# A long convolution by FFT: second-stage products in split one-pass form, one instruction for each complex product

**Profiler page.** One profiled execution on the slowest core, in us unless ns is written; L12 is line 12 of the kernel. 1 busy time (PEld: TensorE's weight loads), 2 busy tenths in 40 slices (PEclk: granted clock), 3 DMA queues, 4 the chain that ended last, 5 costly groups with the idle time before them and its releaser, 6 DMA issues.

```text
span 2203.4 us, 37642 instructions
## 1 busy us (share of the span) xinstructions
PE 2052.3 (93%) x11012; PEld 1694.7 (77%) x11012; DVE 1643.7 (75%) x3538; ACT 966.2 (44%) x1655; POOL 1307.1 (59%) x1554
## 2 busy tenths in 40 slices
PE   7999999999999894699999999988399999999996
PEld 5888888888888653488888888887378888888896
DVE  3888888888888659677777777766477777777785
ACT  2111111111111060367676676666256666666674
POOL 1999999999999630446666666544313333333342
PEclk8999999999999995699999999999699999999998
DMA  3111111111111144111111111112701111111110
GB/s 106 45 50 50 50 50 50 50 50 50 50 50 50 48 197 148 33 28 43 43 43 44 43 43 42 37 31 26 212 20 43 47 46 44 47 47 42 35 42 18
DMA packets 96260, 120.85 MB, mean 55 GB/s; under 512 B 14942, under 2 KB 83682, under 8 KB 95362
## 3 DMA queue, kind: packets, MB, share of 16 engines
q1 hardware_dynamic: 75330, 81.72, 12.7%
q0 software_dynamic: 18624, 36.51, 6.0%
q10 hardware_dynamic: 2176, 1.07, 0.2%
HBM read 82.42 MB, written 38.71 MB: 55 GB/s over the span
## 4 chain that ended last, share of the span: by engine, by line
PE 50%; DVE 2%; ACT 2%; issue 2%; SPq 1%; DMA 1%; POOL 1%; DVEq 0%; ACTq 0%; POOLq 0%
PE bank L1204 8%; PE bank L1206 8%; PE bank L1205 8%; PE bank L1539 7%; PE bank L1541 7%; PE bank L1540 7%; PE bank L1242 2%; PE bank L1199 1%; PE bank L1534 1%; SPq L1156 1%; PE bank L1576 1%; DVE w2s L1679 1%; ACT w2s L1604 1%; ACT ht L1615 1%; DMA w_next<-w2b 0%
## 5 line engine op out<-in xcount | busy, mean ns | idle before, releaser
L1522 POOL DMA_INDIRECT out<-orow,xg_b x194 | 194.9, 1005 | 423.9 <-DVE orow L1688 372.4
L1357 DVE SCALAR_TENSOR_TENSOR ht<-bank,ht 128x512 fp32r<-128x512 f32 x388 | 266.8, 688 | 163.7 <-ACT ht L1294 159.6
L1667 DVE SCALAR_TENSOR_TENSOR ht<-bank,ht 128x512 fp32r<-128x512 f32 x388 | 259.5, 687 | 151.4 <-ACT ht L1615 145.4
L1615 ACT ACTIVATE ht<-bank 128x512 fp32r<-128x512 f32 x388 | 229.0, 599 | 217.6 <-PE bank L1541 217.6
L1177 POOL DMA_INDIRECT regions<-srow,place_a x194 | 193.0, 995 | 209.7 <-DVE place_a L1448 164.6
L1294 ACT ACTIVATE ht<-bank 128x512 fp32r<-128x512 f32 x388 | 230.0, 593 | 174.5 <-PE bank L1206 174.2
L344 ACT ACTIVATE uparts<-us 128x540 fp32r<-128x540 f32 x64 | 41.9, 654 | 589.1 <-PE bank L373 482.6
L1167 POOL DMA_INDIRECT xg_a<-token_rows,pick x194 | 209.5, 1080 | 148.9 <-issue 148.9
L436 DVE TENSOR_TENSOR tmp<-bank,consts 90x512 f32<-90x512 f32 (+1 forms) x320 | 197.6, 618 | 50.3 <-POOL yb L520 37.1
L519 POOL TENSOR_TENSOR side<-tmp 90x256 f32<-90x256 f32 (+1 forms) x320 | 213.0, 666 | 17.7 <-DVE tmp L438 13.1
L520 POOL TENSOR_TENSOR side<-tmp 90x256 f32<-90x256 f32 (+1 forms) x320 | 212.8, 665 | 0.0
(11 more groups left out here) (235 smaller groups left out, 5410.4 us busy)
## 6 DMA issues: line engine op xcount, KB each, us to landing
us<-xc SPq DMA_DIRECT2D x64, 180.0 KB, 2.4
vs<-vc SPq DMA_DIRECT2D x64, 180.0 KB, 2.3
xe<-xc SPq DMA_DIRECT2D x64, 180.0 KB, 2.3
xg_b<-regions SPq DMA_DIRECT2D x41, 260.0 KB, 2.8
token_rows<-big SPq DMA_DIRECT2D x3, 2580.0 KB, 8.2
w_parts<-w1a SPq DMA_DIRECT2D x8, 512.0 KB, 7.3
w_whole<-w2a SPq DMA_DIRECT2D x8, 512.0 KB, 7.9
w_next<-w1b SPq DMA_DIRECT2D x8, 512.0 KB
```

The source lines that it names most:

```text
L1357: V.scalar_tensor_tensor(ht[:, 1, cols], bank[:, g % 4, :], 0.0, ht[:, 0, cols].bitcast(F32), ALU.max, ALU.subtract).then_inc(hid_lo, 1)
L1615: nc.scalar.activation(ht[:, 0, 512 * g:512 * g + 512], bank[:, g % 4, :], ACT.Relu).then_inc(hid_hi, 1)
L1667: V.scalar_tensor_tensor(ht[:, 1, cols], bank[:, g % 4, :], 0.0, ht[:, 0, cols].bitcast(F32), ALU.max, ALU.subtract).then_inc(hid_lo, 1)
```

**Old kernel.**

| what | value |
|---|---|
| median of three runs | 2205.13 us |
| profiled execution, own time / span | 2205.18 / 2203.4 us |
| busy over the span: TensorE, VectorE, ScalarE, GpSimd | 93%, 75%, 44%, 59% |
| busy of 610 us inside the convolution (90 to 700 us): TensorE, VectorE, ScalarE, GpSimd | 610.0, 519.3, 85.4, 598.9 us |
| start to start of two successive gates on GpSimd in the timeline | 406.88 and 417.91: 11.03 us for a channel pair |
| stage 2, one j, as four float32 products of 256 columns | starts at 407.78, 408.21, 408.64 and 409.07: 0.43 us apart |
| stage 1, one product of 256 columns in fp32r | 0.12 us from one start to the next |
| VectorE, one multiplication of 360 / 512 elements a partition | 0.44 / 0.60 us from one start to the next |
| GpSimd, one sum of 180 / 256 elements a partition | 0.53 / 0.69 us from one start to the next |

**Task.**

```python
def _attn_ref(x, v, pos_emb, w1, w2):      # x, v: 2 x 11456 x 128, float32
    h_mlp = np.maximum(pos_emb @ w1, 0.0) @ w2
    h_filt = h_mlp * np.exp(-0.01 * np.arange(S, dtype=np.float32))[:, None]
    u = x * v
    Uf = np.fft.rfft(u, n=2 * S, axis=1)
    Hf = np.fft.rfft(h_filt, n=2 * S, axis=0)
    return x * np.fft.irfft(Uf * Hf[None], n=2 * S, axis=1)[:, :S]

def reference(...):
    x = _attn_ref(...)           # the change acts here
    x = _moe_ref(x, ...)         # two layers of experts, 8 experts each
    return _moe2_ref(x, ...)
```

**Modification.** For j = 0 and 1 (two of the three sequence pairs) stage 2 is made of one-pass fp32r products: z and the table are each split in a rounded part and a remainder, and three products stand for one. ScalarE makes the rounded part of z, VectorE subtracts it to get the remainder (`split_z`, both operands in SBUF), inside VectorE's body behind `split_u` and behind y1. VectorE's two multiplications for a complex product become one instruction over both halves of `tmp`; GpSimd's two sums become one for z and w, with the sign moved into the table, while y keeps two. To make room, the remainder of the input overwrites the input itself, and the spectrum copy `hs` has one buffer instead of two; loads and waits follow that.

```diff
+        ulow = Space(nc, conv.at).take("ulow", [P, 2, 6, N2], F32R)
         us = sb("us", [P, 2, 6, N2], stack=conv)
         vs = sb("vs", [P, 4, N2], stack=conv)
         xe = sb("xe", [P, 4, N2], stack=conv)
-        uparts = sb("uparts", [P, 2, 2, 6, N2], F32R, stack=conv)
+        uhigh = sb("uhigh", [P, 2, 6, N2], F32R, stack=conv)
         f1_parts = sb("f1_parts", [P, 2, 2 * N1], F32R, stack=conv)
+        f2_parts = sb("f2_parts", [N2, 2, 3 * N2], F32R, stack=conv)
+        zhigh = sb("zhigh", [N2, 2, 512], F32R, stack=conv)
...
+        zlow = Space(nc, low + 4 * N2 * D).take("zlow", [N2, 2, 3, 512], F32R)
-        hs = sb("hs", [N2, 2, 2, 2, N1], stack=conv)
+        hs = sb("hs", [N2, 2, 2, N1], stack=conv)
...
-                        wait(act, spec_mul, 2 * k - 2)
-                        nc.scalar.activation(hs[:, 1 - r].rearrange("p a c k -> p (a c k)"),
+                        wait(act, spec_mul, 2 * k)
+                        nc.scalar.activation(hs[:, :].rearrange("p a c k -> p (a c k)"),
                                              bank[0:N2, 2, :], ACT.Copy).then_inc(spectrum, 1)
+                    if on(i, known, 0):
+                        for j in range(2):
+                            act.wait_ge(z_ready, 3 * i + j + 1)
+                            wait(act, s2_done, 3 * i + j - 2)
+                            nc.scalar.activation(zhigh[:, j, :], zb[:, r, j, :], ACT.Copy).then_inc(z_hi, 1)
 
...
                 def stage2(k, j, r):
-                    pe.wait_ge(z_ready, 3 * k + j + 1)
+                    if j < 2:
+                        pe.wait_ge(z_split, 2 * k + j + 1)
+                    else:
+                        pe.wait_ge(z_ready, 3 * k + j + 1)
                     if j == 0:
                         wait(pe, spectrum, k)
                     else:
                         wait(pe, spec_mul, 2 * k - 2 + j)
                     o, z = bank[0:N2, 2 + j, :], zb[:, r, j, :]
-                    pe.matmul(o[:, 0:256], const("f2_c"), z[:, 0:256], start=True, stop=False)
-                    pe.matmul(o[:, 0:256], const("f2_s"), z[:, 256:512], start=False, stop=True)
-                    pe.matmul(o[:, 256:512], const("f2_c"), z[:, 256:512], start=True, stop=False)
-                    pe.matmul(o[:, 256:512], const("f2_ns"), z[:, 0:256], start=False,
-                              stop=True).then_inc(s2_done, 1)
+                    re, im = slice(0, 256), slice(256, 512)
+                    if j < 2:
+                        f = [f2_parts[:, a, :].rearrange("p (c k) -> p c k", c=3) for a in range(2)]
+                        z = [zhigh[:, j, :], zlow[:, r, j, :]]
+                        pe.matmul(o, f[0][:, 0], z[0], start=True, stop=False)
+                        pe.matmul(o, f[0][:, 0], z[1], start=False, stop=False)
+                        pe.matmul(o, f[1][:, 0], z[0], start=False, stop=False)
+                        for c, dst, src in ((1, re, im), (2, im, re)):
+                            pe.matmul(o[:, dst], f[0][:, c], z[0][:, src], start=False, stop=False)
+                            pe.matmul(o[:, dst], f[0][:, c], z[1][:, src], start=False, stop=False)
+                            mm = pe.matmul(o[:, dst], f[1][:, c], z[0][:, src], start=False, stop=c == 2)
+                    else:
+                        f = const("f2").rearrange("p (c k) -> p c k", c=3)
+                        pe.matmul(o[:, re], f[:, 0], z[:, re], start=True, stop=False)
+                        pe.matmul(o[:, re], f[:, 1], z[:, im], start=False, stop=True)
+                        pe.matmul(o[:, im], f[:, 0], z[:, im], start=True, stop=False)
+                        mm = pe.matmul(o[:, im], f[:, 2], z[:, re], start=False, stop=True)
+                    mm.then_inc(s2_done, 1)
 
...
-                def twice(src, cos, sin, rows, width, s, done):
-                    a, b = tmp[0:rows, s, 0, 0:width], tmp[0:rows, s, 1, 0:width]
-                    n = cos.shape[1]
-                    v = src.rearrange("p (a n) -> p a n", n=n)
-                    shape = [rows, width // n, n]
-                    nc.vector.tensor_tensor(a.rearrange("p (a n) -> p a n", n=n), v,
-                                            cos.unsqueeze(1).broadcast_to(shape), ALU.mult)
-                    nc.vector.tensor_tensor(b.rearrange("p (a n) -> p a n", n=n), v,
-                                            sin.unsqueeze(1).broadcast_to(shape), ALU.mult).then_inc(done, 1)
+                def twice(src, table, runs, rows, s, done):
+
+                    n = table.shape[2]
+                    shape = [rows, 2, runs, n]
+                    nc.vector.tensor_tensor(
+                        tmp[0:rows, s, :, 0:runs * n].rearrange("p k (a n) -> p k a n", n=n),
+                        src.rearrange("p (a n) -> p a n", n=n).unsqueeze(1).broadcast_to(shape),
+                        table.unsqueeze(2).broadcast_to(shape), ALU.mult).then_inc(done, 1)
+
+                def turning(name):
+                    return const(name).rearrange("p (k n) -> p k n", k=2)
 
...
+                def split_z(i, j, r):
+                    dve.wait_ge(z_hi, 2 * i + j + 1)
+                    nc.vector.tensor_tensor(zlow[:, r, j, :], zb[:, r, j, :],
+                                            zhigh[:, j, :].bitcast(F32), ALU.subtract).then_inc(z_split, 1)
 
...
-                    twice(bank[:, 5 + j, 0:4 * N2], const("tw3_c"), const("tw3_s"), P, 4 * N2,
-                          SLOT[f"w{j}"], rot3)
+                    twice(bank[:, 5 + j, 0:4 * N2], turning("tw3"), 2, P, SLOT[f"w{j}"], rot3)
 
...
                         split_u(i + 1, 1 - r)
+                    if on(i, known, 0):
+                        split_z(i, 0, r)
                     if on(i, known, 1):
                         if on(i, known, 0):
                             dve.wait_ge(z_ready, 3 * i + 2)
                         else:
                             dve.wait_ge(w_ready, 2 * (i - 3) + 2)
                         times_spectrum(i - 1, 1, r)
+                    if on(i, known, 0):
+                        split_z(i, 1, r)
...
-                def sums(src, dst, half_w, minus_first):
-
-                    (a, b), h = src, half_w
-                    re_op, im_op = (ALU.subtract, ALU.add) if minus_first else (ALU.add, ALU.subtract)
-                    nc.gpsimd.tensor_tensor(dst[0], a[:, 0:h], b[:, h:2 * h], re_op)
-                    return nc.gpsimd.tensor_tensor(dst[1], a[:, h:2 * h], b[:, 0:h], im_op)
-
-                def parts(rows, s):
-                    return tmp[0:rows, s, 0], tmp[0:rows, s, 1]
+                def crossed(s, rows, n, dst):
+
+                    a, b = (tmp[0:rows, s, k, 0:4 * n].rearrange("p (t a n) -> p a t n", t=2, a=2) for k in range(2))
+                    return nc.gpsimd.tensor_tensor(dst, a, b[:, ::-1, :, :], ALU.add)
 
...
-                    z = zb[:, r, j, :]
-                    sums(parts(N2, SLOT[f"z{j}"]), (z[:, 0:256], z[:, 256:512]), 256,
-                         False).then_inc(z_ready, 1)
+                    crossed(SLOT[f"z{j}"], N2, N1,
+                            zb[:, r, j, :].rearrange("p (a t n) -> p a t n", a=2, t=2)).then_inc(z_ready, 1)
 
...
-                    w = [wb[:, r, a, 2 * j:2 * j + 2, :].rearrange("p s n -> p (s n)") for a in range(2)]
-                    sums(parts(P, SLOT[f"w{j}"]), w, 2 * N2, True).then_inc(w_ready, 1)
+                    crossed(SLOT[f"w{j}"], P, N2, wb[:, r, :, 2 * j:2 * j + 2, :]).then_inc(w_ready, 1)
 
```

More of the change, by code:

```diff
@@ L63, in dft_tables @@
         "f1": np.concatenate([np.cos(f1), -np.sin(f1)], 1),
-        "tw_c": np.cos(t1), "tw_s": np.sin(t1),
-        "f2_c": np.cos(f2), "f2_s": np.sin(f2), "f2_ns": -np.sin(f2),
+        "tw": np.concatenate([np.cos(t1), np.cos(t1), -np.sin(t1), np.sin(t1)], 1),
+        "f2": np.concatenate([np.cos(f2), np.sin(f2), -np.sin(f2)], 1),
         "g3_re": np.concatenate([np.cos(f2), np.sin(f2)], 1),
         "g3_im": np.concatenate([-np.sin(f2), np.cos(f2)], 1),
-        "tw3_c": np.cos(t1).T, "tw3_s": np.sin(t1).T,
+        "tw3": np.concatenate([np.cos(t1).T, np.cos(t1).T, np.sin(t1).T, -np.sin(t1).T], 1),
         "f4_c": np.cos(f1).T / N, "f4_ns": -np.sin(f1).T / N,
@@ L273, in build @@
         f1_hi, f1_split = sem("f1_hi"), sem("f1_split")
+        f2_hi, f2_split = sem("f2_hi"), sem("f2_split")
+        z_hi, z_split = sem("z_hi"), sem("z_split")
         s1_done, s2_done, s3_done, s4_done = sem("s1_done"), sem("s2_done"), sem("s3_done"), sem("s4_done")
@@ L313, in load_uv @@
                 def load_uv(i, r):
-                    wait(sp, u_split, i - 1)
+                    wait(sp, s1_done, 3 * i - 3)
                     sp.dma_start(us[:, r, 0:4], xc[:, bass.ds(i, 1)].squeeze(1)).then_inc(x_in[r], 16)
@@ L336, in stage_taps @@
                 def stage_taps(i, r):
-                    wait(act, u_split, i - 1)
+                    wait(act, s1_done, 3 * i - 3)
```

(47 more changed lines are left out.)

**Estimate beforehand.** A ring of waits through GpSimd, ScalarE and VectorE was taken to bound the body: 1.25 - 0.3 - 0.3 - 0.45 = 0.2 us growth, taken as 0.27 with overlaps, times 62 bodies 17 us, giving 2222 us (2200 to 2242).

**Effect.** Slower: a run takes 2.8% more time than it did.

The changed kernel takes 2264.91 us (median of four runs, 2261.76 to 2274.33) against 2204.53 before: ratio 1.0281, 95% interval 1.0248 to 1.0313. It is slower by 60 us, and the forecast of 2222 us (2200 to 2242) had the direction but less than a third of the size.

A forecast was written before the change was run, and what follows sets the result against it.

The forecast's parts named there:

- the ring: Waits from gate to gate through GpSimd, ScalarE and VectorE: 2.37 + 6.40 + 2.26 = 11.03 us hold a body's length.
- its slack: Spare time in the waits from gate to gate before the change: about 0.45 us a body, said to be used up.
- another 0.3 us a body: Upper limit for two more overlaps of GpSimd sums with VectorE subtractions, where GpSimd has no room.
- the sum: Body growth: 1.25 - 0.3 - 0.3 - 0.45 = 0.2 us, taken as 0.27 with possible overlap cost.
- saving of fixed cost: One GpSimd instruction for two saves about 0.15 us; for w0 and w1 together -0.3 us a body.
- VectorE's part: Own work y0 to w0's end about 5.9 us; two subtractions add 1.25, merging four products takes off 0.3.
- GpSimd's two w sums: w0 and w1 up to the next gate: 2.26 us before the change, with merging taking off 0.3.
- the forecast 0.27 us a body: Expected lengthening of each body, times 62 bodies: 17 us slower.
- TensorE's gain: Nine short one-pass products for four of 0.43 us, twice: about 0.7 us a body off TensorE, not shortening the waits.

**Why the prediction was wrong.**

**The main cause.** The kernel is 60 us slower because VectorE's subtractions with both operands in SBUF and GpSimd's sums keep each other out. There are three such subtractions in a body (the work for one pair of channels): the input's, which the kernel before had too, and the two new ones that make the remainder of z. VectorE loses 1.16 us in each body that way, on the ring of waits that sets the body's length. With instructions as many and as large in the same places, but the first operand of the z subtractions taken from PSUM (the remainder of z is then zero), the kernel took 2206.2 us and not 2264.9; with the input's subtraction changed in the same way too, 2184.7 us and every body 10.76 us. In four further kernels, the change among them, the mean body was those 10.76 us plus VectorE's loss, within 0.04 us.

**The ring was the right thing to look at.** The prediction said that not TensorE's load but a ring would set the body: GpSimd's gate of the input, ScalarE's rounding and spectrum copy, VectorE's list from y0 (the product with the spectrum) to w0 (the first rotation on the way back) and GpSimd's two sums for w. Two subtractions put into it would more than use up its slack. The ring does set it: with the two subtractions left out the kernel took 2158.3 us with TensorE busy 600 of 600 us, while with them TensorE was busy 593 of 660.

**The step that failed: the collision's size, and who pays for it.** The prediction saw in the kernel before that a GpSimd sum beside the input's subtraction took 1.22 us where others took 0.73, charged this to GpSimd, said that two more such overlaps could cost up to another 0.3 us a body, and put about 0.07 us into the sum. In the kernel before VectorE's subtraction had begun 0.07 us ahead of GpSimd's sum (411.65 and 411.72), so it kept its 0.70 us and GpSimd waited; in all 53 bodies between 100 and 680 us it took 0.70 or 0.71. After the change three subtractions stand in a body, and often a GpSimd sum begins first: then VectorE waits for that sum to end, and what VectorE loses lengthens the ring. The loss was 1.16 us, some 17 times the 0.07 in the sum. The Trainium skill says in "SBUF — State Buffer", section "Who interferes with whom", that a VectorE instruction with two SBUF inputs contends with a GpSimd instruction that reads SBUF; its section "Summary: rules for kernel authors" adds that the second to issue is fully blocked until the first finishes. This case agrees: a z subtraction of 0.67 us took 1.76 because it began 1.21 us before a GpSimd sum ended, and 0.68 with an operand in PSUM.

**The merging made the sums longer.** The prediction counted one GpSimd sum in place of two only as a saving of fixed cost. Behind a sum of 512 elements a z subtraction took up to 1.76 us, behind one of 256 elements 1.21. With z made by two sums of 256 again the kernel took 2239.4 us, 25 us less, although GpSimd then worked 586 of 600 us. That the length alone does this is argued and not shown, since the subtractions also met other sums in that run.

**The ring's own work was over-estimated, and the direction came out right by luck.** Without any collision the body is 10.76 us, below the 11.00 of the kernel before, where the prediction had 11.2. VectorE's part was sized well (about 6.85 us from y0 to the pick-up of w0, against 6.90 by the sum). Most of the error is in GpSimd's two w sums: 1.60 us from the start of w0 to the gate, against about 1.96 forecast; one sum of 360 elements takes 0.8 us, and merging saved 0.33 each and not 0.15. So by the ring's work alone, which made up 0.2 of the forecast 0.27 us a body, the kernel would have been 20 us faster (2184.7 us) and not slower; it is slower only by the collision that the prediction made small.

**Where TensorE's gain went.** The prediction took 0.7 us a body off TensorE and called it off the path. With the subtractions left out the body fell to 10.35 us, from 10.97 with stage 2 as before and the merged instructions kept: 0.62 us. The change without its subtractions is 46 us faster than the kernel before (2158.3 against 2204.5). Three things take that back: 26 us because the two subtractions are on VectorE's list at all (2184.7), 22 us because the input's subtraction collides (2206.2), 59 us because the two new ones do: -46 + 26 + 22 + 59 = +61 us, against 60 measured.

**The merged instructions** were not the cause. With the split undone and them kept the kernel took 2200.0 us, 4 us less than before, with TensorE at its old load busy all 600 us. A rival that their patterns are slow is out.

**What to carry to other kernels.**

Before adding a VectorE instruction beside a busy GpSimd, look where its operands lie: with two in SBUF, count it as its own time plus what may be left of the GpSimd instruction under way, on whichever engine begins second; with one operand in PSUM it ran undisturbed here (0.68 us). A merged, longer GpSimd instruction saves fixed cost but can lengthen that wait, so weigh the two where such an instruction of VectorE runs beside it. And a slow instruction in a profile tells only who lost the collision there: ask who will lose it after the change, and what hangs on that engine.

**What the runs showed that was not expected.**

The mutual exclusion chains: one late subtraction delays a sum, which delays the next subtraction (1.27, 1.74 and 1.76 us in a row for 0.70, 1.26 and 0.67). And hundredths of a microsecond decide who loses. In the changed kernel, of 48 input subtractions between 100 and 680 us, 21 took 0.70 or 0.71 us and 27 took 1.26 to 1.29: the y sum beside the short ones began from 0.01 us before to 0.01 after them, beside the long ones 0.01 to 0.04 us before. This makes the short and the long bodies, 11.3 and 12.4 us. The chain widens the difference but does not make it: with the z subtractions' operand in PSUM, where none of them is held up, there were still two lengths (10.74 and 11.34 us), and they went when the input's subtraction had an operand in PSUM too.

Moving a subtraction to where GpSimd had been seen idle won only 7 us (2258.2), since GpSimd's idle time ended at the same event that released the subtraction.

One thing stays open: the y sum that runs just ahead of the input's subtraction takes 0.90 to 0.99 us in the changed kernel (0.96 to 1.12 in the kernel before) beside VectorE instructions that read PSUM, and 0.72 to 0.74 when the input's subtraction has an operand in PSUM too. It goes with that subtraction, but how it acts on a sum that began about a microsecond before it was not tried.
